# Fewer blank products of TensorE in a kernel's opening, and one load issued from another engine's queue

**Trace summary.** How to read it: one execution, slowest core, us unless ns; L and a number is a source line. 1 busy time by engine, 2 the same in 40 slices (tenths; PEclk the granted TensorE clock), 3 DMA queues, 4 the chain that set the end, 5 groups by cost and what they waited for, 6 DMA issues and landing times.

```text
span 885.7 us, 23143 instructions
## 1 busy us (share of the span) xinstructions
PE 853.8 (96%) x10270; PEld 728.8 (82%) x10270; DVE 433.3 (49%) x608; ACT 328.8 (37%) x579; POOL 189.5 (21%) x160
## 2 busy tenths in 40 slices
PE   4399999999999999999999999999999999999998
PEld 4389999888887888888888887888888888888887
DVE  6989967927692769176912102123332322323232
ACT  3354554554344444444443456532121212122111
POOL 1168712222231223122322225310000000000000
PEclk7679999999999999999999999999999999999999
DMA  9602536414341434143413172030020202010011
GB/s 294 194 20 65 128 101 192 125 37 119 115 147 54 109 102 152 54 106 104 153 38 82 38 248 108 1 107 1 5 67 1 72 0 73 1 36 1 11 26 36
DMA packets 49267, 73.59 MB, mean 83 GB/s; under 512 B 5520, under 2 KB 31504, under 8 KB 48784
## 3 DMA queue, kind: packets, MB, share of 16 engines
q1 hardware_dynamic: 49088, 72.01, 27.4%
q10 hardware_dynamic: 80, 0.10, 0.0%
HBM read 54.00 MB, written 18.09 MB: 81 GB/s over the span
## 4 chain that ended last, share of the span: by engine, by line
PE 91%; DVE 4%; DMA 2%; POOL 1%; ACT 1%; issue 1%; SPq 0%; POOLq 0%; ACTq 0%; DVEq 0%
PE att L1092 50%; PE acc L1092 41%; POOL act_lo L584 1%; DMA w_raw<-in_w 1%; DMA qb<-in_k_t 0%; DMA ka<-in_k_t 0%; DVE gb L817 0%; ACT act_hi L604 0%; DVE rw L927 0%; DVE rw L916 0%; DVE rw L921 0%; DVE tb L931 0%; DVE gb L852 0%; ACT am L604 0%; DVE tt L948 0%
## 5 line engine op out<-in xcount | busy, mean ns | idle before, releaser
L584 POOL TENSOR_TENSOR act_lo<-act,act_hi 128x512 fp32r<-128x512 f32 (+1 forms) x112 | 134.5, 1201 | 356.7 <-ACT act_hi L604 338.3
L604 ACT ACTIVATE act_hi<-act 128x512 fp32r<-128x512 f32 (+1 forms) x142 | 82.8, 583 | 209.2 <-DVE act L1078 118.4
L1078 DVE TENSOR_TENSOR act<-att,act 128x512 f32<-128x512 f32 x72 | 49.8, 692 | 177.9 <-PE att L1092 177.9
L1092 PE MATMUL acc<-act_hi,w_out_hi 128*128 128x512 f32 (+1 forms) x336 | 126.5, 377 | 2.0 <-POOL act_lo L584 0.9
L1092 PE MATMUL acc<-act_lo,w_out_hi 128*128 128x512 f32 (+1 forms) x336 | 120.9, 360 | 0.0
L1092 PE MATMUL acc<-act_hi,w_out_lo 128*128 128x512 f32 (+1 forms) x336 | 120.8, 360 | 0.0
L1092 PEld LDWEIGHTS acc<-act_hi,w_out_hi 128*128 128x128 f32 x336 | 63.3, 188 | 15.8 <-POOL act_lo L584 3.9
L1092 PEld LDWEIGHTS acc<-act_hi,w_out_lo 128*128 128x128 f32 x336 | 63.4, 189 | 9.8
L1092 PEld LDWEIGHTS acc<-act_lo,w_out_hi 128*128 128x128 f32 x336 | 63.5, 189 | 8.3
L687 ACT ACTIVATE act<-act 128x512 f32<-128x512 f32 (+1 forms) x112 | 63.9, 571 | 3.6
L1092 PE MATMUL att<-x_hi,w_lo 128*128 128x512 f32 x162 | 63.3, 391 | 0.0
(11 more groups left out here) (131 smaller groups left out, 1535.7 us busy)
## 6 DMA issues: line engine op xcount, KB each, us to landing
kb<-in_k_t SPq DMA_DIRECT2D x26, 192.0 KB, 3.5
qb<-in_q_t SPq DMA_DIRECT2D x24, 192.0 KB, 3.5
bv<-in_v_tok SPq DMA_DIRECT2D x12, 384.0 KB, 3.1
kn<-in_k_tok SPq DMA_DIRECT2D x12, 384.0 KB, 3.4
x_scratch<-x_out SPq DMA_DIRECT2D x6, 768.0 KB, 3.5
out<-x_out SPq DMA_DIRECT2D x47, 96.0 KB, 2.2
x_hi_scratch<-y_hi SPq DMA_DIRECT2D x44, 96.0 KB, 2.4
x_lo_scratch<-y_lo SPq DMA_DIRECT2D x44, 96.0 KB, 2.2
```

The source lines that it names most:

```text
L584: nc.gpsimd.tensor_tensor(slot(act_lo, i), slot(act, i), slot(act_hi, i).bitcast(F32), ALU.subtract).then_inc(gl_set, 1)
L604: return nc.scalar.activation(dst, src, ACT.Copy, scale=scale)
L1078: nc.vector.tensor_tensor(a, hid2[(3 * i + j) % 4][:, :], a, ALU.max).then_inc(max_set, 1)
L1092: return nc.tensor.matmul(dst, lhsT, rhs, start=start, stop=stop)
```

**Old kernel.**

| | before |
|---|---|
| time, median of 3 (lowest to highest) | 891.43 us (891.15 to 892.34) |
| profiled execution, its own time | 887.52 us |
| span of that execution in the profile | 885.7 us |
| TensorE busy over the span | 96% |
| mean granted clock of TensorE | 0.979 |
| TensorE busy from 10 to 15 us, from 20 to 35 us | 0.00 us, 0.00 us |
| six blank instructions after the first result | 60.83 us, for 0.94 us |

**Task.**

```python
def _attn_ref(q, k, v, beta):
    k_n = k / (np.linalg.norm(k, axis=-1, keepdims=True) + 1e-06)
    for t in range(S):
        y[:, :, t] = einsum('bhd,bhde->bhe', q[:, :, t], state)
        v_old = einsum('bhde,bhd->bhe', state, k_n[:, :, t])
        state = state + beta[t] * outer(k_n[:, :, t], v[:, :, t] - v_old)

x = attention output as [3072, 384]
x = relu(x @ w_in) ** 2 @ w_out                      # d_ff 2048
x = max(relu(x @ w1), x @ w2, x @ w3) @ w_out2       # d_ff 768
```

**Patch.** Three things. The load of the second chunk's keys (`k_t`, into `qb[:, 1]`), two transfers, is issued by ScalarE's queue as its first work; it was issued by SyncE's queue behind the first chunk's keys. Between the halves of the first merge there is one blank product in place of two. After the values of the first chunk there are three in place of four, and after the first result none in place of three; the four after the merge stay, as do the eight at the start and the sixteen before X. The count of the four places goes from 13 products (26 instructions) to 8 products (16 instructions).

```diff
@@ SyncE, opening
             transposed(ka, k_t, 0, ld_ka)
-            transposed(qb[:, 1], k_t, 1, ld_k1)
             sp.dma_start(betb[:, :, :], beta_blk).then_inc(ld_const, 16)
             sp.dma_start(mask[:, :], mask_in).then_inc(ld_const, 16)
             transposed(kb, k_t, 0, ld_kb)
@@ ScalarE, ahead of its plan
+            for x in range(2):
+                nc.scalar.dma_start(qb[CK * x:CK * x + D, 1].rearrange("d g n t -> d (g n t)"),
+                                    k_t[0, x, :, 1].rearrange("d g n t -> d (g n t)")).then_inc(ld_k1, 16)
             for what, i in plan:
@@ TensorE, merge
                     if r == 0 and j:
                         free_bank((("Q", 0), 1))
-                        keep_busy(2, hid[0])
+                        keep_busy(1, hid[0])
@@ TensorE, plan
-            OPENING_PAUSES = {"T": 4, "V": 4, "Y": 3}
+            OPENING_PAUSES = {"T": 4, "V": 3}
```

**Effect.** Slower: a run takes 0.7% more time than it did.

| | before | after |
|---|---|---|
| time, median of 5 (lowest to highest) | 891.28 us (890.9 to 892.34) | 897.03 us (893.7 to 898.58) |
| profiled execution, its own time | 887.52 us | 893.7 us |
| span of that execution | 885.7 us | 891.9 us |
| mean granted clock | 0.979 | 0.971 |

The change made the kernel slower: the ratio of the times is 1.007 (6.2 us), with a 95% interval of 1.0048 to 1.0092 (4.3 to 8.2 us). The difference of the medians is 5.75 us.

The account below looks back on a forecast made before the run. VectorE and a few handovers were taken to bound the first 62 us, TensorE the rest. The terms 0.19 + 0.1 + 0.25 = 0.54 us took 891.4 to 890.9 us, range 889.6 to 892.6.

Parts of the forecast that it names:

- the one on the keys: Opening, second chunk's keys: issued by ScalarE they are under way about 0.9 us sooner, but only 0.19 us is won.
- The rival: traffic brought forward behind the keys: Opening, posed in the experiments: traffic brought forward by 0.9 us delays the keys, not queue sharing; no chance given.
- The merge: Between the merge's halves: one blank product fewer starts the second half about 0.5 us sooner; 0.1 us counted.
- After the values: Ahead of the first result: two blank instructions fewer start it up to 0.3 us sooner; 0.25 us counted.
- After the first result: Ahead of the first activation: ScalarE's copies bound it, so three blank products fewer win 0.0 us.
- The clock: Opening: new gaps put off the clock's return or make it fall after 61 us; 2 us more, 893 us.

**Why the prediction was wrong.**

The prediction was 890.9 us (889.6 to 892.6), within 0.2% of before; measured were 897.03 us, slower by 0.7% (interval 0.48% to 0.92%).

**The main cause: the load on a second queue takes the DMA engines away from the load that is needed first.** With this part alone the kernel took 895.68 us beside 891.88, ratio 1.0036 (1.0013 to 1.006), that is 3.2 us (1.2 to 5.4) of the 6.2 (4.3 to 8.2) that the ratio of the whole change gives. In the trace of after, the first chunk's keys, issued at 1.20 us as before, landed at 7.5 us in place of 4.5. The second chunk's, issued 0.9 us sooner, landed at 8.0 in place of 6.3. In all four traces with a single queue the two landed at 4.5 to 5.2 and at 6.3 to 7.4 us, in the four with two queues at 7.0 to 7.8 and at 7.2 to 8.1. VectorE's first transpose, which needs the products of both, started at 10.92 and 11.78 us in the two traces with the full change and with the load alone moved. It started at 7.72, 8.63, 8.68 and 8.88 us in the four traces with a single queue. The means, 11.35 and 8.48, differ by 2.9 us. The values' products then follow 44.4 us behind that transpose in after, in before and with the load alone moved. In the three other traces with a single queue they follow 44.9 to 45.1 us behind, as VectorE waited there 0.4 to 0.8 us for TensorE, whose first joining products stood behind the sixteen blanks ahead of them. So the values start at 55.37 and 56.23 us with two queues and at 52.13, 53.66, 53.77 and 53.81 with one: of the 2.9 us, 2.5 are left.

**The step that failed** is the one on the keys: "issued by ScalarE beside the first pair they are under way about 0.9 us sooner ... only the 0.19 us can be won". It said that this load, moved ahead, would win 0.19 us. It took the landing to follow the issue and the first pair's landing to stay where it was. But the DMA engines were 96.6% busy from 2 to 4 us before the change, so an earlier issue could not bring more bytes, only other ones: they moved 0.52 MB in these 2 us before and 0.45 after. In SyncE's single queue the first chunk's 0.39 MB (two transfers of 192 KB) went ahead of the second's. With two queues the engines served both at once (57.6% and 43.9% in the same 2 us), and with only these loads in flight the two chunks landed at 7.0 and 7.2 us. The Trainium skill says in "DMA: Bandwidth & Descriptors", under "Queues, rings and completion order", that each DMA engine goes round robin between the queues that have work for it. Under "Issuing engines are not separate DMA queues" it says that issuing from several engines saves only the sequencer's time. By both, the trace agrees: the 0.9 us of issue was saved, and the two loads came in together.

Two costs add to the late landing, in the traces of before and after. Before, TensorE did the first chunk's products while the second chunk was still under way; after, it had to do both behind the last landing. And by then it had been idle, from about 4.8 to 7.6 us: the granted clock was still 1.00 from 6 to 8 us, and 0.60 from 8 to 10, and the second chunk's products took 2.00 us in place of 1.16. The start of those products, 8.72 in place of 6.32, and their length make 2.40 + 0.84 = 3.24 us, which is the delay of VectorE's chain (3.20).

**The rival: traffic brought forward behind the keys.** With SyncE issuing nothing more until the keys had landed, the first products still started at 7.13 us, beside 4.70 to 5.30 with one queue; with the small rows of coefficients and mask moved to the end, at 7.48. So the second queue alone makes the keys late. But with nothing else in flight VectorE's first transpose started at 9.61 us, 1.1 us behind the 8.48 of the single queue, not 2.9. How much of the rest is the traffic's, through 0.5 to 0.8 us of later start and products that then run at half clock, is not shown: it is one trace, and no timing separates it.

**The merge: 0.1 us was counted, none was seen.** The prediction let the second half of the merge start sooner by one blank product. In after TensorE still waited 0.80 us for VectorE's transposes ahead of the values, so the time between the halves of the merge was not what bound them.

**After the values: 0.25 us was counted, 0.1 us came.** The prediction let the first result start sooner by one blank product. From the start of the values to that of the first result it was 3.75 us before and 3.65 after, and 3.76 with the load alone moved. Even without any blank product it was 3.69. The wait for the padded copies ends there, just behind the blanks.

**After the first result: nothing was counted, and about 0.9 us came where the clock was at half.** From the start of the first result to the first state product it was 15.8 to 16.1 us in the three traces that have the three blanks there and a first result at half clock, and 14.7 to 15.3 us in the four traces without them. The prediction had ScalarE's copies bound this stretch; with the hidden layer's products at half speed that no longer holds, as the time got shorter.

**The clock: nothing was counted in the sum, and its return is worth more than all the sum's terms.** The prediction named it as the strongest way to a slower time, with 893 us, and tied its return to the moment at which TensorE took up work again, about 4 us earlier. That reading did not hold. In the trace of before the clock fell at about 46.3 us, with no pause of TensorE over 0.61 us since 35.9, and was back at about 56.5; the first result took 5.01 us. In after it fell at about 49.4 and was back at 69.8. In the seven traces other than that of before the first result took 7.55 to 7.63 us at 0.50, with the load moved and every blank product in place (three traces) as with the load in its old place and blanks taken away (three). Before has its clock back early in only about half of its executions: of 42 timed ones 21 had a mean granted clock of 0.976 to 0.986, like the profiled one, and took 889.6 us on average, and 16 had 0.975 or less and took 894.0. Without all thirteen blank products none of 12 executions had the early return. So the blank products act on the clock, and the executions of before with the late return took 4.4 us more. That the thirteen cost only 1.6 us in all fits: half of 4.4 us, less the 0.9 us above, is 1.3 us (an estimate). How much of the change's own loss comes by this way isn't shown: of the five executions of after four had 0.975 or less, without the five blank products 14 of 22, and with the load alone moved six of ten can't be sorted. And the 2.6 us by which the traces of before and after differ in the first result can't be charged to the change whole, as at least 16 of the 42 executions of before ran like the slower ones.

**What stays open.** The five blank products taken away alone gave ratios of 1.0019 (0.999 to 1.0047) and 1.0021 (0.9992 to 1.0049), and all thirteen taken away 1.0018 (0.9994 to 1.0042). If the five cost what the two ratios say, 1.7 to 1.9 us, they and the load's 3.2 make 5.0 us, which lies within the 4.3 to 8.2 that were measured; but neither interval leaves out zero, and no run shows whether the two parts simply add.

**What to carry to other kernels.**

Before a load is moved to another engine's queue so that it is issued sooner, read the busy share of the DMA engines at that moment: where they were full here, a second queue added no bandwidth (0.45 MB in 2 us in place of 0.46 to 0.52 in the traces with one queue), and it took away the order that a single queue gave. The load that was needed first then landed with the last one. Keep loads that are needed one after the other in one queue in the order of need, and look at what the first of them would lose, not at what the moved one gains. And before building on a detail of the clock in one profiled execution, look at the mean granted clock of all timed ones: here it splits the executions of the kernel before into two groups 4.4 us apart, and a median of three or five executions says little about which of them a change has moved.

**What the runs showed of the hardware.**

- Two loads of 0.39 MB each in one queue landed at 4.5 to 5.2 and at 6.3 to 7.4 us in four traces; from two queues, with nothing else in flight, at 7.0 and 7.2 us, and with the traffic behind them at 7.3 to 7.8 and at 7.6 to 8.1. The later one gained 0.2 us at most from being issued 0.9 us sooner.
- A first result of 56 products, with TensorE busy all the time, ran at half clock for 7.6 us without the clock's rising; it rose at 69.9 us in after, 3.3 us into the dense products of 256 columns that followed. In the trace of before it rose at about 56.5 us, behind eight blank instructions.
- The same kernel had its clock back early in one execution (at about 56.5 us) and by the mean granted clock in about half of 42, and these were 4.4 us faster; without thirteen blank products, in none of 12.
- TensorE can stop for 1.1 to 1.3 us between two products of one step, with no wait that the profile shows: at the same product in two executions, at others in two more, and not at that step in the rest. In three of the four the clock fell behind it, and together that was worth 3 us, half of what this change cost; in the fourth it stayed at 1.00.
